# Three transposes for a step's attention weights instead of four, and a new opening of loads, splits and first products

## The chip, the cores and the metric

One core of one Trainium2 chip runs the kernel. The metric is the device time of one execution in microseconds, less is better; the median of three executions of the kernel before is 901.72 us.

## The reference, cut to what matters

```python
def _attn_ref(q, k, v):                       # 4 batches, 8 heads, 576 positions, 64 per head
    scores = scale * np.matmul(q, k.transpose(0, 1, 3, 2))
    mask = (rel >= 0) & (rel < 128)           # each query sees its last 128 positions
    scores = np.where(mask, scores + bias[None], -1000000000.0)
    attn = softmax(scores)
    return np.matmul(attn, v)
...
x = attn_out.transpose(0, 2, 1, 3).reshape(2304, 512)
gate = 1.0 / (1.0 + np.exp(-(x @ w_gate)));  val = x @ w_val        # 512 x 1536 each
x = gate * val @ w_out                                              # 1536 x 512
h = (x @ w1) * (x @ w2) @ w3;  result = h @ w_out2                  # 1024 wide, back to 512
```

## The kernel before

The tokens are cut into three passes of 768. Attention is cut into 80 steps. A step is up to 128 queries of one pair of heads, in one or two units of 64 queries; a unit sees 192 keys (`UW`). The first 28 steps (`HEAD`) run before the large products, in 32 slots; the other 52 run one to a section, between the large products. 28 steps for the first pass, 24 for the second, 28 for the third.

In a slot s of the head TensorE does, in this order: `pv(s-4)` (weights times values), `turn(s-3)` (transposes of the weights), the folds of the slot, `scores(s)`. Folds are 64 small products w3 x w_out2, each of three matmuls of 512 columns; they turn two matrices of the last layer into one. A matrix product in float32 is made of three products of rounded high and low parts, so each weight is first split: ScalarE makes the high part, and VectorE (for `wo2`, eight parts of 512 columns) or GpSimd (for `w3`, 16 halves) the low part. `fold_slot` says which slot a fold has; tables derived from it place the splits, the loads and the copies of finished folds.

VectorE does in a slot, in this order: `turned_copy(s-3)`, a copy of a finished fold, the `wo2` low parts of the slot, `reciprocals(s-1)`, `score(s)` (bias and row maximum, from PSUM to `soft`). ScalarE does `out_copy(s-5)`, `exponentials(s-1)`, then the high parts. GpSimd does `normalise(s-1)`, then the `w3` low parts. Each engine keeps its program's order, so what stands behind a waiting instruction waits too. The engines meet through semaphores: `score(s)` waits for `scores(s)`; fold k waits for the low parts of its `wo2` part and its `w3` half.

`turn(n)` transposes 128 x 128 blocks of `soft`, for each of two chunks of keys and each unit: four blocks in a full step, two in a step that starts a batch or has one unit. `soft` has 256 columns per unit, 192 of them used, and blocks are padded by zeros. One copy then takes the transposed blocks from PSUM to `pt`: VectorE's in the head, ScalarE's in the sections, where `turn(m)` stands behind product P5 and `pv(m)` behind product P7. The line of the copy in the profile is L974 (VectorE) or L809 (ScalarE), that of the transposes L644, of scores L629, of `pv` L664, of all products in three parts L607 to L609, of the `wo2` splits L875 and L1083, of the `w3` splits L879 and L1272.

The first loads are issued by SyncE's queue in the order `k(0)`, `w3(0)`, `wo2(0)`, `wo2(1)`, the identity, `k(1)`, `q(1)`, `wo2(2)`, `wo2(3)`, `v(0)`, `wo2(4)`, `w3(1)`, and by ScalarE's queue `q(0)` in two parts and `bias(0)`.

Of the kernel before, what the change touches and what calls it, by code (L numbers as in the profile page):

```python
# [7 lines left out]
ALU = mybir.AluOpType  # L8
# [83 lines left out]
W3_HI_SLOT = by_slot([max(0, fold_slot(4 * h) - 3) for h in range(HALVES)])  # L92
W3_LO_SLOT = by_slot([max(0, fold_slot(4 * h) - 2) for h in range(HALVES)])
# [157 lines left out]
def build(nc, qT, kT, v, bias_of, ident, w3t, wo2, w_gate, w_val, w_out, w1, w2, outT):  # L251
    scratch = nc.dram_tensor("w3_times_wout", (IB, P, DM), F32, kind="Internal").ap()
    ctx = ExitStack()
    with ctx:
# [108 lines left out]

        def soft_cols(n, u):

            return soft[n % 3][:, 4 * u * U + keys_from(n, u):4 * u * U + UW]

        def pt_cols(n):

            c, u = chunks_of(n)[0], units_of(n)  # L370
            return lambda ap: ap[:, :].rearrange("p (c u n) -> p c u n", c=2, u=2)[:, c:2, 0:u, :]

# [77 lines left out]
        def _(sp):  # L450
            def load_w3(hf):
                if hf >= 3:
                    sp.wait_ge(w3_split, hf - 2)
                sp.dma_start(w3_raw[hf % 3][:, :], w3t[hf // 2, :, w3_cols(hf)]).then_inc(w3_in[hf % 3], 16)
# [83 lines left out]
            load_w3(1)  # L538
            load_wo2(5)
# [63 lines left out]
        def _(pe):  # L603
# [28 lines left out]
            def turn(n):  # L632
                if n == 0:
                    pe.wait_ge(eye_in, 16)
                pe.wait_ge(norm_done, n + 1)
                if n == HEAD:
                    pe.wait_ge(x_ready, n)
                else:
                    wait(pe, pt_done, n - 1 if n < HEAD else n)
                for c in chunks_of(n):  # L640
                    for u in range(units_of(n)):
                        src = c * P + u * UW
                        to = (2 * c + u) * P
                        mm = pe.transpose(turn_bank(n)[:, to:to + P], soft[n % 3][:, src:src + P], eye[:, :])  # L644
                mm.then_inc(turned, 1)
# [23 lines left out]
            def fold(k):  # L669

                m, r, hf = k // IB, k % IB, k // 4
                if r % 4 == 0:
                    pe.wait_ge(w3_split, hf + 1)
                if m == 0:
# [52 lines left out]
            def project(e, k, g):  # L727
# [56 lines left out]
        def _(act):  # L784
# [19 lines left out]
            def turned_copy(n):  # L804

                cols = pt_cols(n)
# [47 lines left out]
            def hidden_hi(g, blk):  # L854
# [5 lines left out]
                nc.scalar.copy(h_hi[g % 2][:, piece(blk)], quad[BANK_OUT[blk]][:, 0:TH]).then_inc(h_hi_done, 1)  # L860

            for h in range(2):
                nc.scalar.dma_start(q_units(0, h, h, queries(0) // U), q_from(0, h)).then_inc(q_in[0], 16)
            nc.scalar.dma_start(bias[0][:, :], bias_of[0]).then_inc(bias_in[0], 16)
            act.wait_ge(small_set, 1)
            nc.scalar.activation(rowsum2[:, 0:1], recip[:, 0:1], ACT.Exp)
            for s in range(SLOTS + 1):
                if 0 <= s - LAG_PV - 1 < HEAD:
# [3 lines left out]
                for r in WO2_HI_SLOT.get(s, ()):  # L872
                    cols = slice(r * DM, (r + 1) * DM)
                    act.wait_ge(wo2_in[r], 16)
                    nc.scalar.copy(wo2_hi[:, cols], wo2_raw[:, cols]).then_inc(wo2_hi_done, 1)  # L875
                for hf in W3_HI_SLOT.get(s, ()):
                    act.wait_ge(w3_in[hf % 3], 16 * (hf // 3 + 1))
                    wait(act, fold_half, hf - 3)
                    nc.scalar.copy(w3_hi[hf % 4][:, :], w3_raw[hf % 3][:, :]).then_inc(w3_hi_done, 1)  # L879
                if s == 19:  # L880
# [66 lines left out]
        def _(dve):  # L947
# [108 lines left out]
            def add_up(e, k):  # L1056
# [9 lines left out]
                op.then_inc(acc_done, 1)  # L1066

            nc.vector.memset(tiny[:, :], TINY)
            nc.vector.memset(recip[:, 0:1], 0.0).then_inc(small_set, 1)
            for st in range(3):  # L1070
                units = (QC if st < 2 else QC // 2) // P
                nc.vector.memset(q_units(st, 0, 1, units), 0.0)
                nc.vector.memset(q_units(st, 1, 0, units), 0.0).then_inc(q_zeroed, 1)
            dve.wait_ge(soft_zeroed, 1)
            for s in range(SLOTS + 1):
# [4 lines left out]
                for r in WO2_LO_SLOT.get(s, ()):  # L1080
                    cols = slice(r * DM, (r + 1) * DM)
                    dve.wait_ge(wo2_hi_done, r + 1)
                    nc.vector.tensor_tensor(out=wo2_lo[:, cols], in0=wo2_raw[:, cols], in1=wo2_hi[:, cols],  # L1083
                                            op=ALU.subtract).then_inc(wo2_split, 1)
                if 0 <= s - LAG_NORM < HEAD:
# [299 lines left out]
```

## Time and profile before

| | |
|---|---|
| median of three executions | 901.72 us (901.58 to 901.84) |
| the profiled execution | 900.22 us, of which 898.4 us are its span |
| TensorE matmul busy | 873.4 us, 97% of the span |
| TensorE weight load busy | 821.4 us, 91% |
| VectorE, ScalarE, GpSimd busy | 518.7, 475.9 and 599.2 us |
| DMA | 78.79 MB, 88 GB/s on average |

How to read it: busy times are of instructions, which overlap on TensorE because matmuls are pipelined; what a matmul costs the engine is the distance from its start to the next one's start, not its length. The head ends near 98.5 us, when the first large product begins.

### The profile page before, as it was taken

The numbers are of one execution on the slowest core, as the hardware profiler recorded it, in microseconds if no ns is written. First come the engines' busy times: TensorE is split into PE (matmuls) and PEld (weight loads), VectorE is DVE, ScalarE is ACT, GpSimd is POOL, SyncE is SP. The second block draws the span as 40 slices with busy tenths as digits, with TensorE's granted clock in tenths as the row PEclk, the third lists the DMA queues.
The fourth block names the chain that finished last, engine by engine and source line by source line (L and its number), as shares of the span: only waits on it lengthen the run. The fifth ranks groups of instructions, "written<-read, shape, count | busy, mean of one in ns | idle before, by whom it ended". The sixth has DMA issues, their size and how long they took to land.

```text
span 898.4 us, 15385 instructions
## 1 busy us (share of the span) xinstructions
PE 873.4 (97%) x5272; PEld 821.4 (91%) x5272; DVE 518.7 (58%) x1209; ACT 475.9 (53%) x1043; POOL 599.2 (67%) x502
## 2 busy tenths in 40 slices
PE   6999999999999999899999999999999999999998
PEld 5777989999999999898999999889998999999998
DVE  6454755565457545556455656656676555575554
ACT  6556575657646644657655664734535433345430
POOL 3449499566745886739876663697769877748930
PEclk9999999999999999999999999999999999999999
DMA  7455232313222132323232132121232212212202
GB/s 235 146 170 159 103 105 92 98 44 97 68 81 70 58 97 90 99 84 99 88 105 84 47 94 77 48 69 60 78 100 71 94 71 70 72 48 71 71 24 72
DMA packets 59453, 78.79 MB, mean 88 GB/s; under 512 B 23152, under 2 KB 40688, under 8 KB 59376
## 3 DMA queue, kind: packets, MB, share of 16 engines
q1 hardware_dynamic: 58432, 77.52, 27.0%
q8 instruction: 43, 0.70, 0.3%
q10 hardware_dynamic: 944, 0.30, 0.1%
q14 instruction: 34, 0.28, 0.1%
HBM read 70.98 MB, written 6.82 MB: 87 GB/s over the span
## 4 chain that ended last, share of the span: by engine, by line
PE 77%; POOL 7%; DVE 5%; issue 4%; ACT 4%; DMA 2%; SPq 0%; ACTq 0%; DVEq 0%; POOLq 0%
PE quad_ps L607 13%; PE quad_ps L609 12%; PE quad_ps L608 12%; PE o_ps L607 10%; PE o_ps L609 10%; PE o_ps L608 10%; PE attn_ps L664 4%; PE attn_ps L629 3%; POOL wo_lo L1261 2%; PE attn_ps L644 2%; POOL wq_lo L1248 1%; PE quad_ps L629 1%; PE quad_ps L644 1%; DMA v_sb<-v 1%; ACT soft L790 1%
## 5 line engine op out<-in xcount | busy, mean ns | idle before, releaser
L607 PE MATMUL quad_ps<-xs_hi,wq_hi 128*128 128x384 f32 x840 | 293.1, 349 | 4.2 <-POOL wq_lo L1255 2.7
L609 PE MATMUL quad_ps<-xs_hi,wq_lo 128*128 128x384 f32 x840 | 281.3, 335 | 0.0
L608 PE MATMUL quad_ps<-xs_lo,wq_hi 128*128 128x384 f32 x840 | 281.1, 335 | 0.0
L607 PE MATMUL o_ps<-h_hi,wo_hi 128*128 128x384 f32 x480 | 167.5, 349 | 5.2 <-DVE xf L1064 2.9
L607 PEld LDWEIGHTS quad_ps<-xs_hi,wq_hi 128*128 128x128 f32 x840 | 157.7, 188 | 13.2 <-issue 5.4
L609 PE MATMUL o_ps<-h_hi,wo_lo 128*128 128x384 f32 x480 | 161.3, 336 | 0.0
L608 PE MATMUL o_ps<-h_lo,wo_hi 128*128 128x384 f32 x480 | 160.9, 335 | 0.0
L608 PEld LDWEIGHTS quad_ps<-xs_lo,wq_hi 128*128 128x128 f32 x840 | 158.0, 188 | 0.0
L609 PEld LDWEIGHTS quad_ps<-xs_hi,wq_lo 128*128 128x128 f32 x840 | 157.7, 188 | 0.0
L1248 POOL TENSOR_TENSOR wq_lo<-raw_q,wq_hi 128x768 fp32r<-128x768 f32 x60 | 110.8, 1846 | 67.0 <-ACT wq_hi L826 67.0
L1255 POOL TENSOR_TENSOR wq_lo<-wsum,wq_hi 128x1024 fp32r<-128x1024 f32 x60 | 143.6, 2394 | 8.5
L1211 POOL TENSOR_TENSOR soft<-soft,recip 128x384 f32<-128x384 f32 (+2 forms) x80 | 58.5, 731 | 123.5 <-DVE recip L967 123.5
L1064 DVE TENSOR_TENSOR xf<-o_ps,xf 128x384 f32<-128x384 f32 x144 | 79.6, 555 | 65.9 <-PE o_ps L609 65.0
L1014 DVE TENSOR_TENSOR u<-quad_ps,s 128x384 f32<-128x384 f32 x60 | 33.4, 557 | 141.6 <-PE quad_ps L609 141.6
L860 ACT CAST h_hi<-quad_ps 128x384 fp32r<-128x384 f32 x120 | 57.7, 481 | 93.0 <-DVE quad_ps L1048 93.0
L607 PEld LDWEIGHTS o_ps<-h_hi,wo_hi 128*128 128x128 f32 x480 | 90.1, 188 | 11.8 <-issue 9.8
L608 PEld LDWEIGHTS o_ps<-h_lo,wo_hi 128*128 128x128 f32 x480 | 90.2, 188 | 0.0
L609 PEld LDWEIGHTS o_ps<-h_hi,wo_lo 128*128 128x128 f32 x480 | 90.1, 188 | 0.0
L790 ACT ACTIVATE soft<-soft,negmax 128x192 f32<-128x192 f32 (+1 forms) x144 | 62.0, 432 | 41.1 <-DVE negmax L957 40.9
L1261 POOL TENSOR_TENSOR wo_lo<-wo_lo_raw,wo_hi 128x1024 fp32r<-128x1024 f32 x30 | 71.9, 2395 | 16.5 <-ACT wo_hi L834 16.4
L840 ACT COPY s<-quad_ps 128x384 f32<-128x384 f32 x60 | 28.8, 480 | 100.3 <-PE quad_ps L609 100.3
L852 ACT ACTIVATE sig<-quad_ps 128x384 f32<-128x384 f32 x120 | 58.3, 493 | 43.3 <-DVE quad_ps L1031 20.0
(68 smaller groups left out, 1381.6 us busy)
## 6 DMA issues: line engine op xcount, KB each, us to landing
raw_q<-w SPq DMA_DIRECT2D x24, 512.0 KB, 3.6
raw_q<-w_gate SPq DMA_DIRECT2D x18, 512.0 KB, 3.5
raw_q<-w_val SPq DMA_DIRECT2D x18, 512.0 KB, 4.5
wo_lo_raw<-w_out SPq DMA_DIRECT2D x18, 512.0 KB, 3.6
wo_lo_raw<-w_times_wout SPq DMA_DIRECT2D x12, 512.0 KB, 3.9
w_raw<-w3t SPq DMA_DIRECT2D x16, 256.0 KB, 3.2
outT<-xf SPq DMA_DIRECT2D x8, 384.0 KB, 3.4
q_sb<-qT SPq DMA_DIRECT2D x30, 96.0 KB, 3.5
```

Of the source, the lines that this page charges most:

```text
L607: pe.matmul(out, lh, rh, start=start, stop=False, skip_group_check=onto)
L608: pe.matmul(out, lh, rl, start=False, stop=False, skip_group_check=onto)
L609: return pe.matmul(out, ll, rh, start=False, stop=stop, skip_group_check=onto)
L629: mm = pe.matmul(score_cols(n, u), q_sb[st][:, w], k_sb[st][:, keys], start=True, stop=True)
L790: op = nc.scalar.activation(soft_cols(n, u), soft_cols(n, u), ACT.Exp, scale=-1.0, bias=negmax[:, at + u:at + u + 1], accum_out=rowsum[:, ...
L852: nc.scalar.activation(sig[:, piece(blk)], quad[BANK_OUT[blk]][:, 0:TH], func).then_inc(gated, 1)
L860: nc.scalar.copy(h_hi[g % 2][:, piece(blk)], quad[BANK_OUT[blk]][:, 0:TH]).then_inc(h_hi_done, 1)
L1064: op = nc.vector.tensor_tensor(out=place, in0=ps_o[t % 2][:, 0:TH], in1=place, op=ALU.add)
L1211: nc.gpsimd.tensor_tensor(out=cols, in0=cols, in1=recip[:, at:at + units].unsqueeze(2).to_broadcast([P, units, UW - lo]), op=ALU.mult).the ...
L1248: nc.gpsimd.tensor_tensor(out=wq_lo[m][:, 0:PLAIN], in0=raw_q[m][:, GW:GW + PLAIN], in1=wq_hi[m][:, 0:PLAIN], op=ALU.subtract).then_inc(wq ...
L1255: nc.gpsimd.tensor_tensor(out=wq_lo[m][:, PLAIN:7 * GW], in0=wsum[m][:, :], in1=wq_hi[m][:, PLAIN:7 * GW], op=ALU.subtract).then_inc(wq_sp ...
L1261: nc.gpsimd.tensor_tensor(out=wo_lo[g % 2][:, :], in0=wo_raw[g % 2][:, :], in1=wo_hi[g % 2][:, :], op=ALU.subtract).then_inc(wo_split, 1)
```

## The change

Each step's weights are laid out without padding (`soft` has 192 columns per unit), and a full step is transposed in three blocks of 128 columns. The middle block holds the last 64 keys of unit 0 in its first 64 columns and the first 64 keys of unit 1 in the others. They go to two places in `pt`, by halves of the partitions, so a full step's copy becomes three instructions, other steps' two; the other halves of `pt` are set to zero once, at the start. The folds 0 to 5 move from slots 2 to 4 into slots 1 to 3, the next ones are spread from slot 4 on. The split of `w3(0)` (whose low part VectorE now makes) and of `wo2(0)` stand ahead of the slots. `k(0)` is loaded by ScalarE's queue, behind `q(0)`; SyncE's loads come in another order. TensorE begins with two matmuls of 384 columns on zeros, whose result is not used.

```diff
 def fold_slot(k):
-    return 2 + k * 26 // 44 if k < 44 else 28 + (k - 44) // 5
+    if k < 6:
+        return 1 + k // 2
+    return 4 + (k - 6) * 24 // 38 if k < 44 else 28 + (k - 44) // 5
...
+W3_HI_SLOT = by_slot([fold_slot(4 * h) - (2 if h == 1 else 3) if h else -1 for h in range(HALVES)])
+W3_LO_SLOT = by_slot([fold_slot(4 * h) - (1 if h == 1 else 2) if h else -1 for h in range(HALVES)])
...
-WO2_HI_SLOT = by_slot([r // 2 for r in range(IB)])
-WO2_LO_SLOT = by_slot([1 + r // 2 for r in range(IB)])
+WO2_HI_SLOT = by_slot([r // 2 if r else -1 for r in range(IB)])
+WO2_LO_SLOT = by_slot([1 + r // 2 if r else -1 for r in range(IB)])
...
-        soft = [sb(ctx, f"soft{b}", [P, 2 * KW], F32) for b in range(3)]
+        soft = [sb(ctx, f"soft{b}", [P, 2 * UW], F32) for b in range(3)]
...
+        def blocks_of(n):
+            return ((0,) if 0 in chunks_of(n) else ()) + ((1, 2) if units_of(n) == 2 else (1,))
+        def turned_to(n):
+            to, source = pt[n % 2][:, :].rearrange("p (g n) -> p g n", g=4), turn_bank(n)[:, :].rearrange(
+                "p (g n) -> p g n", g=4)
+            parts = [(to[0:U, 2, :], source[0:U, 1, :])]
+            if 0 in chunks_of(n) and units_of(n) == 2:
+                parts += [(to[U:P, 1, :], source[U:P, 1, :]), (to[:, 0:4:3, :], source[:, 0:3:2, :])]
+            elif units_of(n) == 2:
+                parts += [(to[:, 3, :], source[:, 2, :])]
+            else:
+                parts += [(to[:, 0, :], source[:, 0, :])]
+            return parts
...
-            load_k(0)
             load_w3(0)
             load_wo2(0)
             load_wo2(1)
             sp.dma_start(eye[:, :], ident).then_inc(eye_in, 16)
+            load_wo2(2)
+            load_wo2(3)
+            load_w3(1)
+            load_v(0)
             load_k(1)
             load_q(1)
-            load_wo2(2)
-            load_wo2(3)
-            load_v(0)
             load_wo2(4)
-            load_w3(1)
...
-                for c in chunks_of(n):
-                    for u in range(units_of(n)):
-                        src = c * P + u * UW
-                        to = (2 * c + u) * P
-                        mm = pe.transpose(turn_bank(n)[:, to:to + P], soft[n % 3][:, src:src + P], eye[:, :])
+                for t in blocks_of(n):
+                    cols = slice(t * P, (t + 1) * P)
+                    mm = pe.transpose(turn_bank(n)[:, cols], soft[n % 3][:, cols], eye[:, :])
...
+            pe.wait_ge(soft_zeroed, 1)
+            for _ in range(2):
+                pe.matmul(attn[1][:, 0:2 * UW], soft[0][:, 0:P], soft[0][:, :], start=True, stop=True)
...
-                nc.scalar.copy(cols(pt[n % 2]), cols(turn_bank(n))).then_inc(pt_done, 1)
+                for place, source in turned_to(n):
+                    op = nc.scalar.copy(place, source)
+                op.then_inc(pt_done, 1)
...
+            nc.scalar.dma_start(k_sb[0][:, 0:key_count(0)], kT[0, :, 0:key_count(0)]).then_inc(k_in[0], 16)
             nc.scalar.dma_start(bias[0][:, :], bias_of[0]).then_inc(bias_in[0], 16)
...
+            w3_high(0)
+            wo2_high(0)
...
-                nc.vector.tensor_copy(cols(pt[n % 2]), cols(turn_bank(n))).then_inc(pt_done, 1)
+                for place, source in turned_to(n):
+                    op = nc.vector.tensor_copy(place, source)
+                op.then_inc(pt_done, 1)
...
+            for b in range(2):
+                nc.vector.memset(pt[b][:, :], 0.0)
+            dve.wait_ge(w3_hi_done, 1)
+            nc.vector.tensor_tensor(out=w3_lo[0][:, :], in0=w3_raw[0][:, :], in1=w3_hi[0][:, :], op=ALU.subtract
+                                    ).then_inc(w3_first, 1)
+            wo2_low(0)
```

## Rows read from the trace of the kernel before

**Rows 1.** The page: the chain that ended last, shares of the span by engine.

```profile
PE 77%; POOL 7%; DVE 5%; issue 4%; ACT 4%; DMA 2%; SPq 0%; ACTq 0%; DVEq 0%; POOLq 0%
```

**Rows 2.** Windows: length, busy of PE, PEld, DVE, ACT, POOL, granted clock, DMA share, GB/s.

```profile
20.00:30.00 10.00, 10.00 (x76) 7.87 (x72) 5.57 (x24) 5.79 (x24) 5.03 (x7) 1.00 0.45 122
```

**Rows 3.** Timeline of TensorE, opening: start, length, engine, line, shape, count.

```profile
7.52 2.47 PE L629 MATMUL quad_ps<-k_sb,q_sb 128*128 128x64 f32 x8 [7.52 <-DMA q_sb<-qT]
10.90 0.77 PE L607 MATMUL o_ps<-wo_hi,w_hi 128*128 128x512 f32 x1 [0.91 <-DVE wo_lo L1083]
11.47 0.63 PE L608 MATMUL o_ps<-wo_lo,w_hi 128*128 128x512 f32 x1
11.89 0.63 PE L609 MATMUL o_ps<-wo_hi,w_lo 128*128 128x512 f32 x1
...
13.60 1.15 PE L629 MATMUL quad_ps<-k_sb,q_sb 128*128 128x192 f32 x4
...
15.51 0.39 PE L607 MATMUL o_ps<-wo_hi,w_hi 128*128 128x512 f32 x1
15.74 0.39 PE L608 MATMUL o_ps<-wo_lo,w_hi 128*128 128x512 f32 x1
...
19.75 0.66 PE L664 MATMUL attn_ps<-pt,v_sb 128*64 128x128 f32 x8
20.33 0.66 PE L644 MATMUL quad_ps<-eye,soft 128*128 128x128 f32 x4
20.75 0.48 PE L607 MATMUL o_ps<-wo_hi,w_hi 128*128 128x512 f32 x1
...
25.53 0.44 PE L644 MATMUL quad_ps<-eye,soft 128*128 128x128 f32 x2
25.73 0.48 PE L607 MATMUL o_ps<-wo_hi,w_hi 128*128 128x512 f32 x1
```

**Rows 4.** The same view among the large products.

```profile
147.61 0.60 PE L644 MATMUL attn_ps<-eye,soft 128*128 128x128 f32 x4
147.96 0.42 PE L607 MATMUL quad_ps<-xs_hi,wq_hi 128*128 128x384 f32 x1
```

**Rows 5.** Timeline of all engines, opening.

```profile
2.19 0.63 ACTq L864 DMA_DIRECT2D bias<-bias_of  x1
...
8.89 0.23 DVE L957 CUSTOM_DVE_ANT_0 soft<-quad_ps,bias 128x64 f32<-128x64 f32 x1 [5.46 <-PE quad_ps L629]
...
11.36 0.33 DVE L957 CUSTOM_DVE_ANT_0 soft<-quad_ps,bias 128x192 f32<-128x192 f32 x1
...
11.90 1.38 DVE L1083 TENSOR_TENSOR wo_lo<-wo_lo_raw,wo_hi 128x512 fp32r<-128x512 f32 x2
```

**Rows 6.** Tile bias, first 16 us: time from issue to landing.

```profile
DMA to landing us min/median/max: 4.3/5.0/5.7
```

**Rows 7.** Groups by form: busy, mean ns of one, idle before.

```profile
L974 DVE COPY pt<-quad_ps 128x512 f32<-128x512 f32 x12 | 8.3, 689 | 4.6 <-PE quad_ps L644 4.6
L974 DVE COPY pt<-quad_ps 128x256 f32<-128x256 f32 x16 | 6.8, 424 | 8.2 <-PE quad_ps L644 8.1
L809 ACT COPY pt<-attn_ps 128x512 f32<-128x512 f32 x36 | 20.7, 574 | 2.0 <-PE attn_ps L644 1.8
L809 ACT COPY pt<-attn_ps 128x256 f32<-128x256 f32 x16 | 5.8, 361 | 2.4 <-PE attn_ps L644 2.3
L802 ACT COPY xf<-attn_ps 128x128 f32<-128x128 f32 x64 | 16.8, 263 | 39.9 <-PE attn_ps L664 39.8
```

**Rows 8.** The chain that ended last, in order of time: start, length, what.

```profile
16.36 0.65 PE quad_ps L629 x4
...
111.35 0.56 ACT pt L809
...
117.12 0.44 PE quad_ps L607
...
578.72 0.56 ACT pt L809
```

More of the change, by code:

```diff
@@ L322, in build @@
         bias_in, eye_in = [sem("bias_in0"), sem("bias_in1")], sem("eye_in")
-        w3_hi_done, w3_split = sem("w3_hi_done"), sem("w3_split")
+        w3_hi_done, w3_first, w3_split = sem("w3_hi_done"), sem("w3_first"), sem("w3_split")
         wo2_hi_done, wo2_split = sem("wo2_hi_done"), sem("wo2_split")
@@ L364, in soft_cols @@
         def soft_cols(n, u):
[L366 to L371, printed above, removed]
+            return soft[n % 3][:, u * UW + keys_from(n, u):(u + 1) * UW]
+        def blocks_of(n):
[11 more added lines that the diff above has]
+            return parts
         def q_units(st, h, of, units):
@@ L451, in load_w3 @@
             def load_w3(hf):
-                if hf >= 3:
-                    sp.wait_ge(w3_split, hf - 2)
+                if hf == 3:
+                    sp.wait_ge(w3_first, 1)
+                elif hf > 3:
+                    sp.wait_ge(w3_split, hf - 3)
                 sp.dma_start(w3_raw[hf % 3][:, :], w3t[hf // 2, :, w3_cols(hf)]).then_inc(w3_in[hf % 3], 16)
@@ L671, in fold @@
                 m, r, hf = k // IB, k % IB, k // 4
-                if r % 4 == 0:
-                    pe.wait_ge(w3_split, hf + 1)
+                if k == 0:
+                    pe.wait_ge(w3_first, 1)
+                elif r % 4 == 0:
+                    pe.wait_ge(w3_split, hf)
                 if m == 0:
@@ L804, in turned_copy @@
             def turned_copy(n):
-                cols = pt_cols(n)
                 act.wait_ge(turned, n + 1)
                 wait(act, pv_done, n - 1)
-                nc.scalar.copy(cols(pt[n % 2]), cols(turn_bank(n))).then_inc(pt_done, 1)
+                for place, source in turned_to(n):
+                    op = nc.scalar.copy(place, source)
+                op.then_inc(pt_done, 1)
             def x_hi(inst, j):
@@ L860, in hidden_hi, with w3_high, wo2_high @@
                 nc.scalar.copy(h_hi[g % 2][:, piece(blk)], quad[BANK_OUT[blk]][:, 0:TH]).then_inc(h_hi_done, 1)
+            def w3_high(hf):
+                act.wait_ge(w3_in[hf % 3], 16 * (hf // 3 + 1))
+                wait(act, fold_half, hf - 3)
+                nc.scalar.copy(w3_hi[hf % 4][:, :], w3_raw[hf % 3][:, :]).then_inc(w3_hi_done, 1)
+            def wo2_high(r):
+                cols = slice(r * DM, (r + 1) * DM)
+                act.wait_ge(wo2_in[r], 16)
+                nc.scalar.copy(wo2_hi[:, cols], wo2_raw[:, cols]).then_inc(wo2_hi_done, 1)
             for h in range(2):
                 nc.scalar.dma_start(q_units(0, h, h, queries(0) // U), q_from(0, h)).then_inc(q_in[0], 16)
+            nc.scalar.dma_start(k_sb[0][:, 0:key_count(0)], kT[0, :, 0:key_count(0)]).then_inc(k_in[0], 16)
             nc.scalar.dma_start(bias[0][:, :], bias_of[0]).then_inc(bias_in[0], 16)
@@ L872, in _ @@
                 for r in WO2_HI_SLOT.get(s, ()):
-                    cols = slice(r * DM, (r + 1) * DM)
-                    act.wait_ge(wo2_in[r], 16)
-                    nc.scalar.copy(wo2_hi[:, cols], wo2_raw[:, cols]).then_inc(wo2_hi_done, 1)
+                    wo2_high(r)
                 for hf in W3_HI_SLOT.get(s, ()):
-                    act.wait_ge(w3_in[hf % 3], 16 * (hf // 3 + 1))
-                    wait(act, fold_half, hf - 3)
-                    nc.scalar.copy(w3_hi[hf % 4][:, :], w3_raw[hf % 3][:, :]).then_inc(w3_hi_done, 1)
+                    w3_high(hf)
                 if s == 19:
@@ L1066, in add_up, with wo2_low @@
                 op.then_inc(acc_done, 1)
+            def wo2_low(r):
+                cols = slice(r * DM, (r + 1) * DM)
+                dve.wait_ge(wo2_hi_done, r + 1)
+                nc.vector.tensor_tensor(out=wo2_lo[:, cols], in0=wo2_raw[:, cols], in1=wo2_hi[:, cols],
+                                        op=ALU.subtract).then_inc(wo2_split, 1)
             nc.vector.memset(tiny[:, :], TINY)
@@ L1080, in _ @@
                 for r in WO2_LO_SLOT.get(s, ()):
[L1081 to L1084, printed above, removed]
+                    wo2_low(r)
                 if 0 <= s - LAG_NORM < HEAD:
```

3 lines of the change are left out of this document (removed).

## The prediction, as put on record before the result

> **What bounds the kernel now.** I read the page's chain of waits first: 77% of what ends last is TensorE's own work, and GpSimd, VectorE and ScalarE together hold 16% [rows 1]. Then the windows of the head: from 20 to 30 us TensorE is busy all the time [rows 2], so a microsecond of its work saved or added there moves the end by a microsecond. Last the timeline of the opening. The first scores start at 7.52 us, when q(0) has landed; the first fold starts at 10.90, after a wait. TensorE's matmuls of 512 columns stand 0.42 us apart at 11.47 and 0.23 us apart at 15.51 [rows 3]: the lower and the higher of its clock levels (1.2 and 2.4 GHz). The granted clock in the windows doesn't show that step, the distances do. Slot 5 begins with `pv(1)` at 19.75 [rows 3]. I use this as the mark: before it the opening may wait, behind it I take TensorE as full up to the end of the head.
>
> So the sum has three parts: when slot 5 begins, how much work is left behind it, and what the sections gain.
>
> **The transposes.** A turn of four takes 0.42 us up to the next product (20.33 to 20.75), a turn of two 0.20 (25.53 to 25.73) [rows 3]: 0.11 per transpose in the head. Among the large products a turn of four takes 0.35 [rows 4]; against the same 0.20 that is 0.075. 12 head steps and 36 later ones are full steps and lose one transpose each; one of the 12 lies before slot 5. Behind slot 5 the head saves 11 x 0.105 = 1.15 us. In the sections only TensorE's share of the chain, 77%, turns into time: 36 x 0.075 x 0.77 = 2.1 us.
>
> The Trainium skill ("TensorE: Matmul & The Clock Gate", Part 4: PE-mode transpose) gives some 275 ns for a transpose in a kernel. By it 48 transposes would be worth 13 us; the distances above speak for less than half of that, since a length isn't a distance.
>
> **The copies.** On ScalarE a copy of 512 columns takes 574 ns, one of 256 takes 361, one of 128 takes 263 [rows 7]. A full step's three copies take 263 + 263 + 361 = 887, up to 0.31 us more; the others' two take 526, up to 0.17 more. Instructions that follow each other overlap in part, so I take half, and keep 0 and the whole for the range. It lies beside other work except where the chain passes the copy. It does so ten times, seven times in a full step, from 111.35 to 578.72; there it holds up the rounding of the next weights and GpSimd's split; the first time TensorE goes on at 117.12 only [rows 8]. 7 x 0.15 + 3 x 0.08 = 1.3 us. The sections net: -2.1 + 1.3 = -0.8 us (bounds -2.8 and +0.6). On VectorE 689 and 424 ns [rows 7] rise alike; VectorE is 56% busy in the head [rows 2], and `pv` comes one slot after the turn, behind at least one fold and the scores (0.70 and 0.65 us, below), which cover a copy of 0.85. I cost it at nothing; without that cover it is 0.15 us in each of 12 slots.
>
> **The first scores.** k(0) now stands behind q(0) in ScalarE's queue, where the bias stood: issued at 2.19, landed 5.7 us later, at 7.9 [rows 5, 6]. k(0) has twice the bytes. I take 8.0 for the first scores, between 7.5 (hidden behind q) and 8.6. Bias moves to about 8.6, and ScalarE's table load by the 0.63 us of one more issue [rows 5]. The prefix on VectorE (two memsets, two splits of 0.69 us) lies in the 7.5 us in which TensorE waits for loads; I cost it at nothing. If its loads came late it would hold `score(0)`, by at most its two splits, 1.4 us.
>
> **The loop in slots 1 to 4.** Here the change adds a wait. Before, fold r came at least a slot after the split of `wo2` part r. Now they share a slot: part r is split in slot 1 + r//2, folds 1 to 7 stand in slot 1 + k//2. On VectorE this split stands behind `score(s-1)`, which waits for `scores(s-1)`, which is the last thing in TensorE's slot s-1; and `scores(s)` stands behind the folds. So the two engines take turns. One round:
> - end of the scores' matmuls until `score` starts: 0.35 us. At the low level it was 1.37 us from the first matmul to `score` (7.52 to 8.89) [rows 3, 5];
> - `score`, two units: 0.54 (11.36 to 11.90) [rows 5];
> - `turned_copy`, in slots 3 and 4: 0.6 and 0.85 (from 689 and 424 ns, as above);
> - the first `wo2` low part: 0.69 (1.38 for two) [rows 5], 0.1 to reach TensorE;
> - fold: 0.70 (three at 0.23) and 0.08 for the start, second fold: 0.70, which also covers the second split;
> - `scores`: 0.65 [rows 8], or 0.42 (my estimate) for the step with one unit in slot 4.
>
> Slot 2 takes 3.8 us, slot 3 4.4, slot 4 4.4 (0.25 more for the copy, 0.23 less for the scores): 12.6 us from the end of `scores(1)` to slot 5. Before, from `scores(2)` at 13.60 to slot 5 at 19.75 it was 6.15 us [rows 3]; now it is 0.65 + 4.4 + 4.4.
>
> Up to `scores(1)`, at the low level: `scores(0)` at 8.0, `score(0)` at 9.37 for 0.37 us, split of part 1 until 10.45, fold 1 at 10.6 for 1.3 (three at 0.42 to 0.43), `scores(1)` 1.28. That is 13.2 us. At the high level it is 11.35 (score 8.8, split until 9.9, fold and scores 1.35). Which level holds is the open price. The nearest row is the burst of 2.47 us at 7.52: after it the matmuls were still at the low level, and they were so until about 14.0, 6.5 us after the first [rows 3]. The two added matmuls make a burst of about the same length (four passes of 384 columns; a pass of 192 takes 0.65 / 4 = 0.16 us at the high level [rows 8], so one of 384 takes 0.65 at the low one, 2.6 us in all, once `soft` is zeroed), and then TensorE is idle for some 3 us. I take the low level up to fold 1, the high one inside `scores(1)`: 12.7 us. Slot 5 then begins at 25.3, 5.55 us later than before. Bounds: 23.5 (high level, k hidden) and 27.4 (low level into slot 2).
>
> **The sum.** Slot 5 later by 5.55; two folds more are done by then (eight, not six), 2 x 0.70 = -1.40; transposes in the head -1.15; sections -0.8. Together +2.2 us. The profiled execution of 900.22 us becomes 902.4. It lies 1.5 us under the median of the runs, 901.72, which becomes 903.9: 0.24% slower. 0.2%, 1.8 us, is about what a measurement of this kernel tells from no change.
>
> **The rivals.**
> - *The clock is up at the first scores*, because of the added matmuls. `scores(1)` ends at 11.35, slot 5 begins at 23.95: 4.2 - 1.4 - 1.15 - 0.8 = +0.85 us, 902.6, no change. Against it: the burst at 7.52. For it: no row shows what two bursts with a pause between them do.
> - *Faster: a transpose costs nearer its length than its distance.* I read the distance off turns of four and two; what a removed one is worth could be more where TensorE's queue also waits for its weight load. The turn of two alone is 0.20, 0.10 each with its start. At 0.15 us each, 48 give 7.2 us: 5.55 - 1.4 - 7.2 = -3.0 with copies hidden, 898.7. It decides from 0.125 us on; the 0.075 and 0.11 measured speak against it. By the page's figure above it would be 890 to 893.
> - *Slower by more: the low level persists through the loop*, since TensorE idles 1.5 us and more in each slot of it. Two folds and the scores cost 2.05 us more at the low level (twice 0.70, and 0.65), so one slot gives 905.9, two 908.
> - *The change doesn't do what it says*: folds 0 and 1 are done early, but the time goes into other waits, and slot 5 begins as before. Then -1.4 - 1.15 - 0.8 = -3.3, 898.4. It needs the loop to be absent; both engines keep program order, so I count it with the faster case.
>
> **How the numbers follow.** Forecast 0.42, its own range 903.0 to 905.3; clock up 0.28 (901.4 to 903.2); faster cases 0.19 (896 to 900); low level longer 0.11 (905.3 to 908). The range 899.6 to 906.2 leaves out the faster cases but for their near edge, and the far end of the last one. Faster by over 0.2% (under 899.9): 0.18. Within (to 903.5): 0.38, clock up and the lower edge of the forecast. Slower: 0.44.
>
> **What would show it.** In the profile after: first scores at 8.0 to 8.3; matmuls of the first folds 0.43 apart (0.23 if the first rival is right); waits of the first fold of slots 2, 3 and 4 for VectorE's split, 1 to 2 us each, and starts of `scores` 3.8 to 4.4 us apart; `pv(1)` near 25.3; the first large product 3.0 us later than before (5.55 - 2.55); a full turn 0.31 us up to the next product in the head and 0.28 in the sections; copies of 887 ns in sum on ScalarE. Wrong if slot 5 begins before 22, or if full turns shrink by 0.13 us or more.

## The result and the profile after

The kernel after takes 912.13 us (median of 5 executions, 911.27 to 915.52), the kernel before 901.58 beside it (5, 900.4 to 901.84). The ratio is 1.0126, with an interval of 1.0114 to 1.0138: 1.3% slower. Its profiled execution took 911.27 us, of which 909.5 are span; before 900.22 and 898.4. I had said 903.9, range 899.6 to 906.2: the side was right, the size was not (+2.2 us said, +10.55 measured).

Three marks divide the 11.1 us that the span grew by. The page of the profile after, first its shares of the chain of waits by engine, against [rows 1]:

```profile
PE 71%; POOL 10%; DVE 6%; issue 6%; ACT 5%; DMA 2%; SPq 1%; ACTq 0%; DVEq 0%; POOLq 0%
```

TensorE lost 6 points, GpSimd won 3, "issue" 2, VectorE, ScalarE and SyncE's queue 1 each. The timeline of TensorE, opening, against [rows 3] (`pv` is L680 now, scores L647, transposes L660, products L625 to L627, VectorE's `wo2` splits L1107, GpSimd's `w3` splits L1317, VectorE's copies of the turns L1008):

```profile
7.41 0.71 PE L647 MATMUL quad_ps<-k_sb,q_sb 128*128 128x64 f32 x4 [2.57 <-DMA k_sb<-kT]
...
9.41 0.79 PE L625 MATMUL o_ps<-wo_hi,w_hi 128*128 128x512 f32 x1 [0.43 <-DVE wo_lo L1107]
10.00 0.63 PE L626 MATMUL o_ps<-wo_lo,w_hi 128*128 128x512 f32 x1
10.43 0.63 PE L627 MATMUL o_ps<-wo_hi,w_lo 128*128 128x512 f32 x1
10.86 1.33 PE L647 MATMUL quad_ps<-k_sb,q_sb 128*128 128x192 f32 x4
13.53 0.50 PE L625 MATMUL o_ps<-wo_hi,w_hi 128*128 128x512 f32 x1 [1.34 <-DVE wo_lo L1107]
...
15.03 0.81 PE L647 MATMUL quad_ps<-k_sb,q_sb 128*128 128x192 f32 x4
...
17.66 0.47 PE L625 MATMUL o_ps<-wo_hi,w_hi 128*128 128x512 f32 x1 [1.60 <-DVE wo_lo L1107]
...
19.12 0.81 PE L647 MATMUL quad_ps<-k_sb,q_sb 128*128 128x192 f32 x4
...
22.50 0.50 PE L625 MATMUL o_ps<-wo_hi,w_hi 128*128 128x512 f32 x1 [1.72 <-DVE wo_lo L1107]
...
24.41 0.66 PE L680 MATMUL attn_ps<-pt,v_sb 128*64 128x128 f32 x8
25.00 0.55 PE L660 MATMUL quad_ps<-eye,soft 128*128 128x128 f32 x3
25.30 0.48 PE L625 MATMUL o_ps<-wo_hi,w_hi 128*128 128x512 f32 x1
```

The turn-taking of TensorE and VectorE is there: a wait for a `wo2` low part at the head of slots 2, 3 and 4. Slot 5 begins at 24.41, where it began at 19.75: +4.66. The first large product starts at 108.87, before at 98.99: +9.88. From there to the end it is 800.6 us, before 799.4: +1.2. So 9.88 - 4.66 = 5.22 us were lost between slot 5 and the end of the head, where I had counted a gain of 2.55.

The waits of TensorE in the whole head (engine, line and tile, what it waited for, sum, times, longest); the first row lies behind slot 5, the second ahead of it:

```profile
PE attn_ps L680 <- DMA v_sb<-v: 5.2, 3, 2.6
PE o_ps L625 <- DVE wo_lo L1107: 5.1, 4, 1.7
```

The first row is what I missed: `pv` waits for v at 35.39, 55.34 and 78.45. Before, the same row had 1.1 us. The chain of waits into the first of these:

```profile
27.87 1.25 POOL w_lo L1317
29.14 0.33 SPq L473
...
29.99 0.43 SPq L484
...
30.46 0.61 SPq L490
...
31.80 0.60 SPq L497
32.44 2.90 DMA v_sb<-v
...
35.39 0.44 PE attn_ps L680 x4
```

v (L497) is issued at 31.80, behind k (L484) and q (L490). All of them stand in SyncE's queue behind a load of `w3` (L473), which waits until GpSimd has split the `w3` half whose buffer it takes. In before, the load of `w3` stood behind v in the same slot (slots 7, 14 and 21, whose loads of v these three waits are for). The timeline of SyncE's queue around the second wait, before and then after:

```profile
44.09 0.33 SPq L465 DMA_DIRECT2D k<-kT  x1
...
46.78 0.60 SPq L478 DMA_DIRECT2D v_sb<-v  x1
...
47.94 0.58 SPq L454 DMA_DIRECT2D w_raw<-w3t  x1
```

```profile
50.30 0.33 SPq L473 DMA_DIRECT2D w_raw<-w3t  x1
50.68 0.43 SPq L484 DMA_DIRECT2D k<-kT  x1
51.16 1.26 SPq L490 DMA_DIRECT2D q<-qT  x2
52.46 0.60 SPq L497 DMA_DIRECT2D v_sb<-v  x1
```

The split that this load waited for is at 48.98 with 1.30 us; it ends at 50.28 and the load goes at 50.30. Behind the stall the clock fell as well:

```profile
55.34 0.44 PE L680 MATMUL attn_ps<-pt,v_sb 128*64 128x128 f32 x4 [1.89 <-DMA v_sb<-v]
...
56.59 0.63 PE L627 MATMUL o_ps<-wo_hi,w_lo 128*128 128x512 f32 x1
57.02 0.63 PE L625 MATMUL o_ps<-wo_hi,w_hi 128*128 128x512 f32 x1
```

From 56.59 the matmuls of 512 columns are 0.43 us apart, the lower level; the window from 50 to 60 us has a granted clock of 0.83, its neighbours 1.00. Five such matmuls and the scores (L647, 1.28 us on the chain instead of 0.65) cost about 5 x 0.2 + 0.63 = 1.6 us more than at the higher level.

One more loss behind slot 5 is in no row of TensorE's matmul waits except for two short ones (0.5 us, put down to "issue"). Where one fold and the scores of a one-unit step stand between a turn and the next `pv`, `pv` now comes late. From the chain of waits:

```profile
42.07 0.04 DVE pt L1008
...
42.67 0.44 DVE pt L1008
43.11 0.04 issue
43.15 0.66 PE attn_ps L680 x8
```

The three copies of VectorE take 1.03 us, from 42.07 to 43.10, and `pv` starts behind them at 43.15. It does so in seven places, 0.05 to 0.11 us behind the end of the last copy; in three of them the trace names the copy as what `pv` waited for, in four nothing. The distance from the start of such scores to `pv` is 0.42 us in before where no v is missing, and in e2_opening (below), which has after's schedule and the old copy, 0.41 to 0.42 in all cases. In after it is 0.58 to 0.80 in these seven places (from 28.97, 42.56, 47.72, 64.10, 69.25, 84.92 and 90.08): 1.5 us in sum, the two short waits included.

### The profile page after: what moved, and what is told of

The parts are those of the page before. It is cut to its first block, busy times and chain, and to the rows that moved or that the text cites. A ratio compares the mean times of both kernels' runs of the same rounds, so it can differ in the third digit from the quotient of the medians.

```text
span 909.5 us, 15427 instructions
## 1 busy us (share of the span) xinstructions
PE 873.5 (96%) x5228; PEld 817.6 (90%) x5228; DVE 521.9 (57%) x1252; ACT 486.3 (53%) x1131; POOL 596.5 (66%) x501
## 4 chain that ended last, share of the span: by engine, by line
PE 71%; POOL 10%; DVE 6%; issue 6%; ACT 5%; DMA 2%; SPq 1%; ACTq 0%; DVEq 0%; POOLq 0%
PE quad_ps L625 12%; PE quad_ps L627 11%; PE quad_ps L626 11%; PE o_ps L625 10%; PE o_ps L627 9%; PE o_ps L626 9%; PE attn_ps L680 3%; POOL wo_lo L1306 3%; PE attn_ps L647 2%; POOL wq_lo L1293 2%; PE attn_ps L660 1%; ACT soft L812 1%; PE quad_ps L647 1%; POOL soft L1256 1%; DVE h_lo L1088 1%
## 5 line engine op out<-in xcount | busy, mean ns | idle before, releaser
L625 PE MATMUL quad_ps<-xs_hi,wq_hi 128*128 128x384 f32 x840 | 293.4, 349 | 5.5 <-POOL wq_lo L1300 4.0
L627 PE MATMUL quad_ps<-xs_hi,wq_lo 128*128 128x384 f32 x840 | 281.6, 335 | 0.0
L625 PE MATMUL o_ps<-h_hi,wo_hi 128*128 128x384 f32 x480 | 167.6, 349 | 6.7 <-DVE xf L1099 4.5
L625 PEld LDWEIGHTS quad_ps<-xs_hi,wq_hi 128*128 128x128 f32 x840 | 157.8, 188 | 14.7 <-POOL wq_lo L1300 6.0
L627 PE MATMUL o_ps<-h_hi,wo_lo 128*128 128x384 f32 x480 | 161.3, 336 | 0.0
L627 PEld LDWEIGHTS quad_ps<-xs_hi,wq_lo 128*128 128x128 f32 x840 | 157.7, 188 | 0.0
L1099 DVE TENSOR_TENSOR xf<-o_ps,xf 128x384 f32<-128x384 f32 x144 | 79.4, 554 | 63.8 <-PE o_ps L627 62.6
L625 PEld LDWEIGHTS o_ps<-h_hi,wo_hi 128*128 128x128 f32 x480 | 90.1, 188 | 13.7 <-issue 8.9
L627 PEld LDWEIGHTS o_ps<-h_hi,wo_lo 128*128 128x128 f32 x480 | 90.1, 188 | 0.0
L1306 POOL TENSOR_TENSOR wo_lo<-wo_lo_raw,wo_hi 128x1024 fp32r<-128x1024 f32 x30 | 71.8, 2395 | 16.3 <-ACT wo_hi L857 16.2
```

Source lines behind the costliest of these rows:

```text
L625: pe.matmul(out, lh, rh, start=start, stop=False, skip_group_check=onto)
L627: return pe.matmul(out, ll, rh, start=False, stop=stop, skip_group_check=onto)
L1099: op = nc.vector.tensor_tensor(out=place, in0=ps_o[t % 2][:, 0:TH], in1=place, op=ALU.add)
L1306: nc.gpsimd.tensor_tensor(out=wo_lo[g % 2][:, :], in0=wo_raw[g % 2][:, :], in1=wo_hi[g % 2][:, :], op=ALU.subtract).then_inc(wo_split, 1)
```

## The experiments

Times are medians in us; each kernel has the kernel before beside it on the same chip. The marks are from the one profiled execution: start of slot 5, start of the first large product, and what of the span lies behind that. Single executions of one opening differ: after's profiled execution, the fastest of its five, begins slot 5 at 24.41, and e4_w3_later and e12_after_v_first, whose code ahead of it is nearly the same, at 26.60 and 26.52, with TensorE longer at the lower level. So for the head I compare the stretches from slot 5 to the first large product.

| kernel | us | before | ratio (95%) | slot 5 | first large product | behind it |
|---|---|---|---|---|---|---|
| before | | 901.58 | | 19.75 | 98.99 | 799.4 |
| after | 912.13 | 901.58 | 1.0126 (1.0114 to 1.0138) | 24.41 | 108.87 | 800.6 |
| e1_turns | 902.61 | 901.10 | 1.0019 (1.0009 to 1.0028) | 20.44 | 99.07 | 801.3 |
| e2_opening | 912.74 | 901.10 | 1.0126 (1.0110 to 1.0142) | 25.18 | 108.51 | 801.3 |
| e3_old_slots | 903.78 | 901.10 | 1.0027 (1.0016 to 1.0038) | 22.30 | 100.80 | 801.8 |
| e4_w3_later | 907.48 | 901.10 | 1.0069 (1.0052 to 1.0085) | 26.60 | 103.69 | 801.2 |
| e5_copies | 902.39 | 900.86 | 1.0019 (1.0009 to 1.0028) | 20.05 | 99.69 | 800.9 |
| e6_w3_earlier | 925.63 | 900.86 | 1.0269 (1.0251 to 1.0287) | 20.11 | 124.18 | 799.6 |
| e7_fixed | 906.17 | 900.86 | 1.0063 (1.0046 to 1.0080) | 25.82 | 102.71 | 800.8 |
| e8_fixed_old_turns | 904.03 | 900.86 | 1.0038 (1.0023 to 1.0053) | 25.30 | 102.10 | 799.8 |
| e9_skip | 898.70 | 901.02 | 0.9972 (0.9962 to 0.9983) | 20.61 | 100.33 | 796.9 |
| e10_added | 901.79 | 901.02 | 1.0002 (0.9992 to 1.0011) | 20.00 | 98.96 | 801.0 |
| e11_v_first | 900.84 | 901.02 | 0.9997 (0.9988 to 1.0006) | 20.90 | 100.22 | 799.7 |
| e12_after_v_first | 907.60 | 901.02 | 1.0079 (1.0065 to 1.0093) | 26.52 | 105.92 | 801.7 |

### The halves of the change: e1_turns, e2_opening

My theory on seeing the trace was that the opening's tables cost nearly all, by the loads of `w3`; the rival was that the new turns, with their longer copies, do it. e1_turns is before with the three transposes, the split copies and the new layout alone. e2_opening is after with the old ones:

```diff
-                for t in blocks_of(n):
-                    cols = slice(t * P, (t + 1) * P)
-                    mm = pe.transpose(turn_bank(n)[:, cols], soft[n % 3][:, cols], eye[:, :])
+                for c in chunks_of(n):
+                    for u in range(units_of(n)):
+                        src = c * P + u * UW
+                        to = (2 * c + u) * P
+                        mm = pe.transpose(turn_bank(n)[:, to:to + P], soft[n % 3][:, src:src + P], eye[:, :])
...
-                for place, source in turned_to(n):
-                    op = nc.scalar.copy(place, source)
-                op.then_inc(pt_done, 1)
+                cols = pt_cols(n)
+                nc.scalar.copy(cols(pt[n % 2]), cols(turn_bank(n))).then_inc(pt_done, 1)
...
```

> The kernel before with the turns alone: three transposes and three (or two) copies per step, `soft` without padding, `pt` zeroed once; loads, splits and folds as before. Theory A (the loss comes from the opening's loop and from SyncE's queue, where loads of w3 now stand ahead of loads of v): the head is 1.0 to 1.3 us shorter, the sections 0 to 1.5 us longer, so 900.5 to 902.5 us. Rival B (the copies are the cause: they hold VectorE and ScalarE, and the other waits follow from that): 905 us or more, with stalls for v in the head.

> The changed kernel with the four transposes and the one copy of before: only the new fold slots, the order of loads, the early splits and the two added matmuls. A: slot 5 begins at 24 to 25 us, the waits for v of 2 us and more are there, 910 to 914 us. B: 902 to 905 us.

The new turns alone make 1.5 us (1.0019), the opening alone makes all of it (1.0126). In e2_opening the three waits for v are there again, at 36.31, 55.88 and 77.31, with 0.84, 1.56 and 2.72 us. e1_turns lies just above what I had expected (900.5 to 902.5), e2_opening inside it.

### The tables of the opening: e3_old_slots, e4_w3_later

e3_old_slots is after with the fold slots of before, and so with all tables derived from them; e4_w3_later moves nothing but the loads of `w3` from the fourth half on:

```diff
 def fold_slot(k):
-    if k < 6:
-        return 1 + k // 2
-    return 4 + (k - 6) * 24 // 38 if k < 44 else 28 + (k - 44) // 5
+    return 2 + k * 26 // 44 if k < 44 else 28 + (k - 44) // 5
```

```diff
-W3_LOAD_SLOT = by_slot([max(0, fold_slot(4 * h - 12) - 2) if h >= 3 else -1 for h in range(HALVES)])
+W3_LOAD_SLOT = by_slot([max(0, fold_slot(4 * h - 12) - 1) if h >= 3 else -1 for h in range(HALVES)])
```

> The changed kernel with the fold slots of before (the tables for splits and loads of w3 follow them); load order, early splits, added matmuls, turns and copies as changed. A: both the loop and the waits for v go, slot 5 begins before 20 us, the first large product at 97 to 98.5, 899 to 902 us. B or C (C: the order of the first loads or k(0) behind q(0) is the cause): 906 us or more.

> The changed kernel, with each load of w3 from part 3 on in SyncE's queue one slot later, so that loads of k, q and v of that slot stand ahead of it. A: slot 5 begins at 24.4 as in the changed kernel, but the waits for v shrink to those of before (1 us in all), with the drop of the clock behind one of them; the head ends 4 to 6 us earlier, 906 to 908 us. B and C: 911 to 913 us.

e3_old_slots is 2.7 us slower than before, not 10.6; I had expected no loss (899 to 902 us). It still has a wait of 0.6 us for v, and a new one, 2.47 us for GpSimd's half 1 of `w3`, at 19.08. In e4_w3_later no wait for v is left. Its waits of TensorE:

```profile
PE o_ps L625 <- DVE wo_lo L1107: 4.7, 3, 1.7
PE quad_ps L647 <- DMA k_sb<-kT: 2.7, 1, 2.7
PE attn_ps L680 <- issue: 0.5, 2, 0.3
```

It gains 4.7 us on after in the medians. Its profiled execution had a slower opening (slot 5 at 26.60; matmuls 0.43 us apart up to 13 us and from 23.69 to 25.40 again), so the stretch behind slot 5 says more: 103.69 - 26.60 = 77.1 us, after 84.5, before 79.2. That is 2.1 below before. It is near the 2.55 that I had counted partly by luck: before's own 1.1 us of waits for v are gone as well, and the 1.5 us that VectorE's copies cost are in it.

### The same fault put into before: e6_w3_earlier

```diff
-W3_LOAD_SLOT = by_slot([max(0, fold_slot(4 * h - 12) - 2) if h >= 3 else -1 for h in range(HALVES)])
+W3_LOAD_SLOT = by_slot([max(0, fold_slot(4 * h - 12) - 3) if h >= 3 else -1 for h in range(HALVES)])
```

> The kernel before with each load of w3 from part 3 on one slot earlier in SyncE's queue, so that it waits for a split of the next slot and stands ahead of that slot's loads of k, q and v; nothing else. A (the order in SyncE's queue makes the waits for v): waits for v of 1 to 3 us at three places or more, the head 4 to 10 us longer, 905 to 911 us. Rival C (the waits for v come from the later opening or from DMA traffic): 901 to 902 us.

One slot earlier, on before, costs 24.8 us, more than I had expected. The stretch behind slot 5 is 104.1 us, 24.8 more than in before. The waits for v are 16.5 us of that; for the rest, the granted clock is 0.50 (the lower level) for most of the time from 34 to 40, 61 to 64, 85 to 91 and 99 to 101 us. TensorE's row for v in the waits says:

```profile
PE attn_ps L664 <- DMA v_sb<-v: 17.6, 7, 4.7
```

The waits of SyncE's queue from 24 to 97 us name the same load, in before (1st), e6_w3_earlier (2nd), after (3rd) and e4_w3_later (4th):

```profile
SPq L454 <- POOL w_lo L1272: 19.2, 8, 4.0
```

```profile
SPq L454 <- POOL w_lo L1272: 38.6, 8, 6.1
```

```profile
SPq L473 <- POOL w_lo L1317: 30.2, 10, 4.4
```

```profile
SPq L473 <- POOL w_lo L1317: 15.6, 8, 3.7
```

The kernel before has the wait too, 19 us of it; it does little harm there, since the loads of v of slots 7, 14 and 21, which come behind k and q and are used two slots later, stand ahead of it.

### v ahead of k and q: e11_v_first, e12_after_v_first

```diff
             for s in range(SLOTS + 1):
+                for j in range(2, HEAD_JOBS + 1):
+                    if s == FIRST[j - 1] + LAG_PV:
+                        load_v(j)
                 for j in range(3, len(JOBS)):
                     if s == end_of(before(j)) and s <= HEAD:
                         load_k(j)
                         load_q(j)
-                for j in range(2, HEAD_JOBS + 1):
-                    if s == FIRST[j - 1] + LAG_PV:
-                        load_v(j)
```

> The kernel before with SyncE's loads of v ahead of the loads of k and q of the same slot, in the head. If the queue's order makes the waits for v, the three waits of before (0.4 to 0.6 us each beyond the scores' end) go, and the head is 1 to 1.5 us shorter: 899.5 to 900.2 us. If DMA traffic makes them, no change.

> The changed kernel with v ahead of k and q in the same way; loads of w3 stay a slot ahead of them. v is issued 1.7 us earlier behind the same blocked load of w3, so the waits of 0.8, 2.0 and 2.7 us shrink to 0, 0.3 and 1.0, and the clock doesn't fall behind the second: 5 to 6 us less than the changed kernel, 906 to 908 us. If the waits aren't SyncE's: 911 to 913.

After with v first gains 4.5 us on after. Its waits for v shrink from 5.2 us to 2.3, none over 1.0:

```profile
PE attn_ps L680 <- DMA v_sb<-v: 2.3, 4, 1.0
```

In its queue v is issued at 52.84, right behind the load of `w3` at 52.46, not 2.2 us behind as in after. On before the same edit changes nothing that can be measured (0.9997): the waits near 30 and 49 us are gone, one of 1.32 us stands at 64.76 where before had 0.51 at 63.54. I had expected 1 us less; in the kernel before, the order of v, k and q alone isn't what costs.

### What the turns are worth: e5_copies, e9_skip

e5_copies is before, with its four transposes, and the copy cut in parts, all of them over all 128 partitions. e9_skip is before without the third transpose in the 35 full steps of the sections but the first, so that it leaves out part of the computation and a block of the weights is stale:

```diff
+        def turned_to(n):
...
+            if 0 in chunks_of(n) and units_of(n) == 2:
+                groups = (2, 1, slice(0, 4, 3))
+            elif units_of(n) == 2:
+                groups = (2, 3)
+            else:
+                groups = (2, 0)
+            return [(to[:, g, :], source[:, g, :]) for g in groups]
```

```diff
                 for c in chunks_of(n):
                     for u in range(units_of(n)):
+                        if n > HEAD and len(chunks_of(n)) == 2 and units_of(n) == 2 and (c, u) == (1, 0):
+                            continue
```

> The kernel before with its one copy per step taken apart into three (two in the other steps), of the same 512 (256) columns in all; four transposes as before. It prices the copies alone. ScalarE's three copies were 0.80 us from the first to the next instruction in the run of the turns alone, against 0.46 before. A: the sections grow by 3 to 5 us (more than the turns alone, which also save 0.11 us per full step on TensorE), 904 to 906 us. Rival: the transposes saved are worth nothing and the copies cost what the turns alone cost, 902.5.

> The kernel before, but in the sections a full step's transpose of the second chunk of unit 0 is left out (35 transposes less; that part of the weights is then stale), one copy per step as before. It prices the transposes alone. By my prediction's step (0.1 us each, TensorE's 77% share of the chain) 2.1 to 3.5 us less than before, 897.5 to 899. Rival, from the section starts of the turns alone: each saves 0.09 us where TensorE sets the pace, and the next place where GpSimd's and ScalarE's chain decides takes the sum back; then 0 to 1 us less, 900 to 901 us.

Without the transposes the time falls by 2.3 us (0.9972), and in the profile 2.5 us behind the first large product, 0.07 per transpose. I had read 0.075 off the distances. The Trainium skill ("TensorE: Matmul & The Clock Gate", Part 4: PE-mode transpose) has some 275 ns for one of 128 x 128 in bf16 in a kernel. Taken as a price for the float32 ones here, an estimate, it would make the 35 worth 9.6 us; this run rules that out, whatever a single one's length is.

The copies cost more than the transposes give. e5_copies came out at 902.39, where I had expected 904 to 906, and the rival there (the saved transposes are worth nothing) had named 902.5; e9_skip refutes its reason. So the new turns' split copies cost more than e5_copies' whole ones: e1_turns has both the gain and the cost, and is 1.5 us slower.

What lies behind the first large product has the same code in six kernels with the old turns (before, e2_opening, e6_w3_earlier, e8_fixed_old_turns, e10_added, e11_v_first) and in six with the new ones (after, e1_turns, e3_old_slots, e4_w3_later, e7_fixed, e12_after_v_first). One profiled execution of each, in us:

| behind the first large product | old turns: mean (from, to) | new turns |
|---|---|---|
| all | 800.1 (799.4 to 801.3) | 801.2 (800.6 to 801.8) |
| TensorE's waits, summed | 12.8 (12.3 to 13.7) | 16.3 (15.8 to 16.9) |
| the rest | 787.3 (787.1 to 787.6) | 784.9 (784.1 to 785.8) |

The rest falls by 2.4 us: the transposes. The waits grow by 3.5 us, which I put down to the copies. Most of it stands, from before to after, in the waits for GpSimd's `wq_lo` (2.7 to 4.0), for its `soft` (1.2 to 2.0) and for VectorE's `xf` (2.9 to 4.5). In e5_copies the waits are 13.4 us and in e9_skip 13.2, in the range of the old turns. So neither whole copies in parts nor fewer transposes alone make them; no run has the half-partition copies with four transposes.

The chain of waits between two sections passes the copy; e1_turns, then e5_copies, against the 0.56 at 111.35 in [rows 8]:

```profile
111.43 0.05 ACT pt L821
...
111.96 0.37 ACT pt L821
112.33 0.74 ACT wq_hi L839
```

```profile
112.05 0.05 ACT pt L816
...
112.19 0.54 ACT pt L816 x2
112.73 0.74 ACT wq_hi L834
```

From the first copy to the next instruction it is 0.90 us in e1_turns, 0.68 in e5_copies, 0.56 before: +0.34 and +0.12. Other full steps of the sections say the same: from start to start, in the mean, 0.80, 0.58 and 0.47 us.

### The added matmuls: e10_added

```diff
+            pe.wait_ge(soft_zeroed, 1)
+            for _ in range(2):
+                pe.matmul(attn[1][:, 0:2 * UW], soft[0][:, 0:P], soft[0][:, 0:2 * UW], start=True, stop=True)
             for s in range(SLOTS):
```

> The kernel before with the two added matmuls on zeros at TensorE's start, nothing else. If they bring the higher clock level to the first scores and folds, the folds of slot 2 stand 0.23 us apart and not 0.42 and slot 5 begins up to 1.5 us earlier, 899.5 to 900.5 us; if the level falls in the 3 us of idle time behind them, no change (within 0.5 us).

1.0002, no change. In the profiled execution they do something, and not enough. TensorE's timeline:

```profile
2.23 2.93 PE L749 MATMUL attn_ps<-soft 128*128 128x384 f32 x4 [2.23 <-POOL soft L1268]
7.51 1.50 PE L629 MATMUL quad_ps<-k_sb,q_sb 128*128 128x64 f32 x8 [2.35 <-issue]
10.61 0.80 PE L607 MATMUL o_ps<-wo_hi,w_hi 128*128 128x512 f32 x1 [1.59 <-POOL w_lo L1275]
11.20 0.63 PE L608 MATMUL o_ps<-wo_lo,w_hi 128*128 128x512 f32 x1
```

The first scores take 1.50 us instead of 2.47 [rows 3], so they ran at the higher level. After the pause that follows, the folds' matmuls are 0.43 us apart as before (the next stands at 11.63). The microsecond goes mostly into the wait ahead of the folds (1.59 us, before 0.91).

The higher level at the first scores is no sure effect of the added matmuls. Seven other kernels have them too, and only after shows it (0.71 us for four matmuls at 7.41). In e2_opening, e4_w3_later, e7_fixed, e8_fixed_old_turns and e12_after_v_first the same four take 1.22 or 1.23 us, in e3_old_slots the eight take 2.50. e12_after_v_first starts them at 7.39, as early as after. What decides it no run here shows.

### Both repairs of the opening: e7_fixed, e8_fixed_old_turns

e7_fixed is after with the loads of `w3` as in e4_w3_later and the `wo2` splits one slot ahead of their folds; e8_fixed_old_turns is the same with the old turns.

```diff
-WO2_HI_SLOT = by_slot([r // 2 if r else -1 for r in range(IB)])
-WO2_LO_SLOT = by_slot([1 + r // 2 if r else -1 for r in range(IB)])
+WO2_HI_SLOT = by_slot([r // 2 - 1 if r > 1 else -1 for r in range(IB)])
+WO2_LO_SLOT = by_slot([r // 2 if r > 1 else -1 for r in range(IB)])
...
             wo2_high(0)
+            wo2_high(1)
...
             wo2_low(0)
+            wo2_low(1)
```

> The changed kernel with both waits mended: loads of w3 from part 3 on one slot later, and each split of wo2 a slot ahead of its fold (part 1 ahead of the slots). A: no turn-taking between TensorE and VectorE in slots 1 to 4, slot 5 at 19 to 21 us, first large product at 98 to 100, 901 to 903 us. If the loop isn't what holds the opening: 906 to 908, as with the loads alone mended.

> As the run before this one, with the four transposes and one copy per step of the kernel before. A: 1.5 to 2 us less than it, since the turns alone cost 1.7 us: 899.5 to 901.5 us, at or under the kernel before. Rival: same as it.

I had expected 901 to 903 for e7_fixed; it is 906.17. The turn-taking is gone, and one wait stands in its place:

```profile
19.43 0.77 PE L625 MATMUL o_ps<-wo_hi,w_hi 128*128 128x512 f32 x1 [4.24 <-POOL w_lo L1319]
```

Fold 4 needs half 1 of `w3`, which GpSimd splits only behind the normalising of a step, at 16.92, in 2.45 us; e8_fixed_old_turns waits 3.25 us in the same place and e3_old_slots 2.47. So the early folds have a second limit right behind the first. What comes behind that limit (the loads and splits of the next `w3` halves) I didn't move. With the old turns it is 2.1 us less (904.03; I had expected 899.5 to 901.5). No version of the whole computation is measurably faster than the kernel before.

## Why the prediction was right or wrong

**The loop in slots 1 to 4: right.** The waits for the split stand where I put them (1.34, 1.60, 1.72 us; I said 1 to 2), the scores start 4.17, 4.09 and 4.87 us apart (I said 3.8 to 4.4), and slot 5 begins at 24.41 against 25.3. Of the 0.9 us, 0.4 is in the loop (12.2 us, not 12.6) and 0.5 ahead of it, where errors of both signs met: the first scores 0.6 earlier and 0.5 shorter up to `score` (8.31), fold 1 and `scores(1)` 0.7 longer, at the lower level throughout (9.41 to 12.19). The scores of slot 1 end at 12.19, I had 12.7; in e4_w3_later they end at 13.0. Slot 5 begins at 24.41, 25.18, 26.52 and 26.60 in the four kernels with this loop (after, e2_opening, e12_after_v_first, e4_w3_later); 25.3 lies within that, and the hit is in part luck.

**The first scores: too dear.** They start at 7.41, not at 8.0; behind q(0) in ScalarE's queue k(0) came no later than q(0) had before. In e3_old_slots they start at 8.64, so the landing varies.

**The rival "clock up at the first scores": half of it happened, in this execution.** In after the first scores and fold 0 are at the higher level (matmuls 0.24 us apart at 8.19), fold 1 and `scores(1)` are not. e10_added has the same burst, the folds behind the pause are at the lower level, and the time is unchanged. In six other kernels with the added matmuls the first scores are at the lower level.

**The transposes: right.** A full turn takes 0.30 us to the next product in the head (25.00 to 25.30; I said 0.31). The sections' 2.1 us measured 2.3 to 2.5 in e9_skip and 2.4 in the table of six and six. The rival of a dearer transpose falls.

**The copies on ScalarE: mis-sized.** I took half of the additional instructions' time, 0.15 us for a full step. Measured on the chain it is 0.34. By my own count of ten places that is 7 x 0.34 + 3 x 0.08 = 2.6 us instead of 1.3. The waits behind the first large product grew by 3.5 us, so that count is low too. The sections net are -2.4 + 3.5 = +1.1 us over the six and six (+1.2 in after, +1.9 in e1_turns), where I had -0.8; my own range ended at +0.6. (Its other end, -2.8, doesn't follow from my terms: 36 x 0.075 is 2.7.)

**The copies on VectorE: put at nothing, and wrong.** "I cost it at nothing", I wrote, because at least one fold and the scores (0.70 and 0.65 us) cover a copy of 0.85. The three copies take 1.03 us, and in seven places the scores are those of a one-unit step, for which I had 0.42 myself. They cost 1.5 us, and e2_opening, with the old copy, has none of it.

**Behind slot 5: wrong, and it is most of the miss.** The step was "behind it I take TensorE as full up to the end of the head". From slot 5 to the first large product I had 79.24 - 2.55 = 76.7 us; it measured 84.5. Of these 7.8 us the three waits for v are 4.1 (5.2, less the 1.1 of before), the lower clock behind the second 1.6, VectorE's copies 1.5, and a wait for ScalarE's `xf` at 95.76 is 0.6. I had followed the moved folds to the splits of `wo2`, but not to the loads of `w3`. Their slots come from `fold_slot` too: from slots 0, 2, 4, 7, 9, 11 and so on they went to 0, 1, 3, 5, 8, 10 and so on. v is loaded in slots 7, 9, 11, 14 and so on, behind k and q where these fall in the same slot. The loads of v that make TensorE wait are those of slots 7, 14 and 21. In before a waiting load of `w3` stood behind each of them in its slot; now it stands two slots, one and one ahead, and k, q and v wait with it. The rows that would have told me were in the trace: SyncE's queue waited 19.2 us for GpSimd, and `pv` already waited three times for v, 1.1 us in all, twice for a v of these slots (at 30.39 and 49.35), so there was no slack for what stood behind. Three runs show it and a fourth agrees: e4_w3_later brings the stretch to 77.1, e12_after_v_first to 79.4 by another way, e6_w3_earlier makes the loss on before, 104.1, and e3_old_slots, which moves the folds back as well, has 78.5. That the fall of the clock at 56.4 comes from the wait ahead of it is my reading and not shown: it is missing in e12_after_v_first, but also behind the longest wait of after.

**The sum with what was measured:** 4.66 + 5.22 + 1.2 = 11.1 us of span. I had 5.55 - 2.55 - 0.8 = 2.2. The 8.9 us between them are -0.9 ahead of slot 5, 7.8 behind slot 5 and 2.0 in the sections.

## What to carry to other kernels

When a schedule table moves, list everything that is derived from it, DMA issues included, and for each one that waits look at what stands behind it in its queue: a harmless wait becomes a stall of all that it now stands ahead of. A split and its use in the same slot of two engines that keep their order make them take turns; spacing them one slot removes that only until the next producer's limit. Price small copies by the distance from the first one's start to the next other instruction.

## What the runs showed of the hardware

- A copy of 64 partitions x 128 from PSUM takes ScalarE 252 ns, about as long as one of 128 x 128 (258); three with two of these in front take 0.90 us, three of full partitions 0.68, one of 512 columns 0.56.
- The granted clock can fall after a pause while TensorE is at work again: after 1.89 us of idleness up to 55.34 the distances went from 0.23 to 0.43 us at about 56.4. A longer pause, 2.60 us up to 78.45, had no such effect (matmuls 0.24 us apart at 79.32). In e2_opening it was the other way round: none behind 1.56 us at 55.88, a fall behind 2.72 us at 77.31 (0.43 us apart from 78.57). So the length of one pause doesn't tell.
- The lower level shows in the granted clock only in part of the cases. In after it is 0.50 from 9 to 11 us, with matmuls 0.43 us apart. In before it is 1.00 from 10 to 14 us, with the same distances [rows 3].
- A split on GpSimd of 512 columns (float32, two inputs) took 1.27 to 1.30 us, but 1.98 beside VectorE's `xs_lo` (two inputs, after, at 71.27) and 2.45 beside its two `wo2` splits (e7_fixed, at 16.92); beside a copy from PSUM it stayed at 1.30 (after, at 48.98). The Trainium skill ("GPSIMD Engine Reference", section 1, Specifications) says that the two share SBUF interfaces and contend where VectorE reads two inputs from SBUF; these rows agree. Which of the two pays isn't fixed: in before GpSimd started 0.02 us behind VectorE (15.98) and took 1.80 us, VectorE 2.36 for two splits, which take 1.38 alone (11.90, [rows 5]); in e7_fixed GpSimd started 0.05 us ahead, took 2.45, and VectorE's two took 1.28. Since the loads of `w3` wait for that split, it lengthens their hold on the queue.
